# Attention and mixer: whole-array score matmuls, values in four pieces, the exponential one tile ahead of the copy

### What is the reference?

```python
def attention(q, k, v):                     # 4 batches, 8 heads, 1152 rows, 64 columns
    q = q.reshape(B, H, S // 2, 2, D).mean(axis=3)          # 576 pooled queries a head
    scores = (q @ k.transpose(0, 1, 3, 2)) / sqrt(D)
    attn = exp(scores - scores.max(-1))
    return (attn / (attn.sum(-1) + 1e-9)) @ v

x = attention(q, k, v).transpose(0, 2, 1, 3).reshape(4, 576, 512)
h = x.transpose(0, 2, 1) @ U @ V            # over the 576 rows, rank 32
u = x + h.transpose(0, 2, 1)
out = u + relu(u @ w_ch1) @ w_ch2           # 512 -> 2048 -> 512
```

### What was edited?

- A head's keys now lie in 128 rows, high parts in 64 and low parts in the other 64, and the queries' parts are held twice. Each bank of scores is the sum of a matmul with the queries' high part and one with their low part, over all 128 rows; the product low by low is added with them. A tile has six matmuls (the ninth tile, which holds queries of both heads, twelve). The keys come from memory at 128 x 1152 for each head instead of 128 x 768.
- The values of the pair before come in four pieces, in the steps 1, 3, 5 and 7. The transposed blocks that ScalarE copies have a second buffer.
- ScalarE takes the exponential of tile t + 1 before the copy of tile t's transposes.
- u_ab lies over the raw keys and is loaded in the last pair.

```diff
@@ -56,7 +56,9 @@
         v_ab = whole.enter_context(nc.sbuf_tensor("v_ab", [P, 2 * SQ], F32R))
         under_hidden = ExitStack()
 
-        u_ab = under_hidden.enter_context(nc.sbuf_tensor("u_ab", [P, NQT, 2, RR], F32))
+        k_raw_ab = under_hidden.enter_context(nc.sbuf_tensor("k_raw_ab", [P, 2, S], F32))
+        u_ab = k_raw_ab[:, :, :].rearrange("p x c -> p (x c)")[:, 0:NQT * 2 * RR] \
+            .rearrange("p (t n r) -> p t n r", t=NQT, n=2)
         trio = [whole.enter_context(nc.psum_tensor(f"trio{n}", [P, 3, BANK], F32)) for n in range(2)]
         solo = [whole.enter_context(nc.psum_tensor(f"solo{n}", [P, BANK], F32)) for n in range(2)]
 
@@ -84,14 +86,16 @@
             SLOTS = (4, 5)
             SLOT = [0, 2, 1, 3, 0, 3, 1, 4, 2]
             LATE_KTS = 6
-            k_raw = [sb(f"k_raw{x}", [P, 2 * C3]) for x in "AB"]
+            k_raw = [k_raw_ab[:, x, :] for x in range(2)]
             q_raw = [sb(f"q_raw{x}", [P, 2, SQ]) for x in "AB"]
             q_sum = [sb(f"q_sum{x}", [P, SQ]) for x in "AB"]
-            kT = [[[sb(f"kT{x}{p}_{h}", [P, 2 * C3], F32R) for h in ("hi", "lo")] for p in range(2)] for x in "AB"]
+            kT = [[sb(f"kT{x}{p}", [P, S], F32R) for p in range(2)] for x in "AB"]
             qT = [[[sb(f"qT{x}{p}_{h}", [P, QCOLS], F32R) for h in ("hi", "lo")] for p in range(2)] for x in "AB"]
             v_keys = [[sb(f"v_keys{x}{p}", [P, NKT, D]) for p in range(2)] for x in "AB"]
             probs = [sb(f"probs{n}", [P, S]) for n in range(2)]
-            pT = [sb(f"pT{w}", [P, 4, NKT, SLOTS[w], BLOCK]) for w in range(2)]
+            pT = [sb(f"pT{w}", [P, 4, LATE_KTS, SLOTS[w], BLOCK]) for w in range(2)]
+            pT_late = [[sb(f"pT_late{w}{p}", [P, 4, NKT - LATE_KTS, SLOTS[w], BLOCK]) for p in range(2)]
+                       for w in range(2)]
             stage = [sb(f"stage{w}", [P, 4, LATE_KTS, SLOTS[w], BLOCK]) for w in range(2)]
             oT = sb("oT", [P, SQ + HALF])
             v_ab_raw = q_raw[0]
@@ -126,8 +130,7 @@
             u_in, v_ab_in, v_ab_hi, v_ab_cut = sem("u_in"), sem("v_ab_in"), sem("v_ab_hi"), sem("v_ab_cut")
             sum_safe, inv_ready = sem("sum_safe"), sem("inv_ready")
 
-            VALUES_AT = {0: (0, 6, 9), 1: (0, 0, 2), 2: (0, 2, 4), 3: (0, 4, 6),
-                         4: (1, 6, 9), 5: (1, 0, 2), 6: (1, 2, 4), 7: (1, 4, 6)}
+            VALUES_AT = {1: [(0, 6, 9), (0, 0, 2)], 3: [(0, 2, 6)], 5: [(1, 6, 9), (1, 0, 2)], 7: [(1, 2, 6)]}
             COPY_AT = {3: 0, 7: 1}
             TURN_AT = 8
             ROUTES = [(0, 0), (2, 2), (1, 1), (3, 3), (0, 1), (2, 3), (1, 0), (3, 2),
@@ -155,9 +158,9 @@
                     return [(x, g * P + x * P)]
                 return [(0, MIX * P), (1, 0)]
 
-            def turned(t):
-
-                return (pT[half_of(t)][:, :, LATE_KTS:NKT, SLOT[t], :],
+            def turned(p, t):
+
+                return (pT_late[half_of(t)][p][:, :, :, SLOT[t], :],
                         ps_probs.rearrange("p (k a n) -> p a k n", k=3, a=4))
 
             def each_pair(eng, body):
@@ -194,10 +197,13 @@
                 for x in range(2):
                     sp.wait_ge(q_added[x], 1)
                     load_q(x, 1)
-                sp.dma_start(u_ab[:, :, :, :], moe_U).then_inc(u_in, 16)
 
                 def pair(m, p, first, last):
                     i = 2 * m + p
+                    if last:
+                        for x in range(2):
+                            sp.wait_ge(k_cut[x], PAIRS)
+                        sp.dma_start(u_ab[:, :, :, :], moe_U).then_inc(u_in, 16)
                     if not first:
                         move(i - 1, 1 - p, 1)
                     move(i, p, 0)
@@ -225,10 +231,10 @@
                 def cut_keys(x, j, p):
 
                     pool.wait_ge(k_in[x], 16 * (j + 1))
-                    nc.gpsimd.tensor_tensor(kT[x][p][0][:, :], k_raw[x][:, :], ones[:, :].broadcast_to([P, 2 * C3]), ALU.mult
+                    nc.gpsimd.tensor_tensor(kT[x][p][:, :], k_raw[x][:, :], ones[:, :].broadcast_to([P, S]), ALU.mult
                                             ).then_inc(k_hi[x], 1)
                     pool.wait_ge(k_hi[x], j + 1)
-                    nc.gpsimd.tensor_tensor(kT[x][p][1][:, :], k_raw[x][:, :], kT[x][p][0][:, :].bitcast(F32),
+                    nc.gpsimd.tensor_tensor(kT[x][p][D:P, :], k_raw[x][D:P, :], kT[x][p][D:P, :].bitcast(F32),
                                             ALU.subtract).then_inc(k_cut[x], 1)
 
                 def add_queries(x, j):
@@ -288,30 +294,12 @@
                         pe.wait_ge(q_cut[t], i + 1)
                     if not (begin and t < 2):
                         pe.wait_ge(probs_done, n - 1)
-                    n_tile = n
-                    heads = query_cols(t)
-                    hi_hi, hi_lo, lo_hi = (0, 0), (1, 0), (0, 1)
-                    lower = [(2, hi_hi, e) for e in range(len(heads))] + \
-                            [(0, term, e) for e in range(len(heads)) for term in (hi_hi, hi_lo, lo_hi)]
-                    upper = [(1, term, e) for e in range(len(heads)) for term in (hi_hi, hi_lo, lo_hi)] + \
-                            [(2, term, e) for e in range(len(heads)) for term in (hi_lo, lo_hi)]
-                    seen = {}
-                    for slot in range(len(upper)):
-                        for half, todo in enumerate((lower, upper)):
-                            if slot >= len(todo):
-                                continue
-                            c, (a, b), e = todo[slot]
-                            x, at = heads[e]
-                            rows = slice(half * D, (half + 1) * D)
-                            cols = slice(C3, 2 * C3) if c == 2 else slice(0, C3)
-                            seen[c] = seen.get(c, 0) + 1
-                            if c == 2 and seen[c] == len(heads) + 1:
-                                pe.wait_ge(third_begun, n_tile + 1)
-                            mm = pe.matmul(score_banks(p, t)[:, c, :], qT[x][p][a][rows, at:at + P],
-                                           kT[x][p][b][rows, cols], start=(seen[c] == 1),
-                                           stop=(seen[c] == 3 * len(heads)))
-                            if c == 2 and seen[c] == len(heads):
-                                mm.then_inc(third_begun, 1)
+                    parts = [(x, at, h) for x, at in query_cols(t) for h in range(2)]
+                    for c in range(3):
+                        for e, (x, at, h) in enumerate(parts):
+                            mm = pe.matmul(score_banks(p, t)[:, c, :], qT[x][p][h][:, at:at + P],
+                                           kT[x][p][:, c * C3:(c + 1) * C3],
+                                           start=(e == 0), stop=(e == len(parts) - 1))
                     mm.then_inc(scores_full, 1)
 
                 def turn_probs(i, p, t, first):
@@ -343,17 +331,18 @@
                     if lo == 0:
                         pe.wait_ge(moved[w][p], 256 * (m + 1))
                     for kt in range(lo, hi):
+                        at = pT[w][:, :, kt, :, :] if kt < LATE_KTS else pT_late[w][p][:, :, kt - LATE_KTS, :, :]
                         begin, end = kt == LATE_KTS, kt == LATE_KTS - 1
                         for x in range(2):
                             s = (2, 3)[w] * x
                             mm = pe.matmul(ps_out[x * D:(x + 1) * D, 0:2 * P].rearrange("p (a n) -> p a n", a=4),
                                            v_keys[x][p][:, kt, :],
-                                           pT[w][:, :, kt, s:s + 2, :].rearrange("p a s n -> p a (s n)"),
+                                           at[:, :, s:s + 2, :].rearrange("p a s n -> p a (s n)"),
                                            start=begin, stop=end)
                         for x in range(2) if w == 1 else ():
                             mm = pe.matmul(ps_out[x * D:(x + 1) * D, 2 * P:2 * P + HALF]
                                            .rearrange("p (a n) -> p a n", a=2), v_keys[x][p][:, kt, :],
-                                           pT[w][:, 2 * x:2 * x + 2, kt, 2, :], start=False, stop=end,
+                                           at[:, 2 * x:2 * x + 2, 2, :], start=False, stop=end,
                                            skip_group_check=True)
                     if hi == NKT:
                         mm.then_inc(early_used, 1)
@@ -387,12 +376,12 @@
                         ahead = (i, p, t + 1) if t < MID else (i + 1, 1 - p, 0)
                         if not (last and t == MID):
                             scores(*ahead, begin=first and t < MID)
+                        for piece in VALUES_AT.get(t, ()) if not first else ():
+                            values(m - 1 + p, 1 - p, *piece)
+                        if t == TURN_AT and not first:
+                            turn_out(i - 1)
                         if t == 0 and not first and not (isinstance(i, int) and i == 1):
                             turn_halves(i - 2)
```

(41 more changed lines are left out.)

### Where does the old version spend its time?

One profiled execution on the slowest core, in us unless ns is written; L12 is line 12 of the kernel. 1 busy time (PEld: TensorE's weight loads), 2 busy tenths in 40 slices (PEclk: granted clock), 3 DMA queues, 4 the chain that ended last, 5 costly groups with the idle time before them and its releaser, 6 DMA issues. The chain is left out here.

```text
span 891.8 us, 15630 instructions
## 1 busy us (share of the span) xinstructions
PE 861.2 (97%) x5888; PEld 678.8 (76%) x5888; DVE 436.8 (49%) x496; ACT 360.1 (40%) x671; POOL 297.0 (33%) x208
## 2 busy tenths in 40 slices
PE   4789999999999999999999999999999999999998
PEld 3566666766666766666657999999999999899997
DVE  5867877777877777878516213212212212212111
ACT  4656666666666666666414421111111111111110
POOL 3675775555775555770037520000000000000000
PEclk9999999999999999999999999999999999999999
DMA  5898888898888898985658000000000000001001
GB/s 203 221 240 223 221 221 210 239 257 219 230 210 223 233 252 226 228 218 136 154 169 285 1 1 36 1 1 36 1 1 35 0 0 35 0 0 35 1 0 36
DMA packets 47746, 112.31 MB, mean 126 GB/s; under 512 B 10336, under 2 KB 14432, under 8 KB 47712
## 3 DMA queue, kind: packets, MB, share of 16 engines
q1 hardware_dynamic: 34464, 73.30, 30.9%
q10 hardware_dynamic: 13248, 38.54, 15.8%
HBM read 50.46 MB, written 4.72 MB: 62 GB/s over the span
## 5 line engine op out<-in xcount | busy, mean ns | idle before, releaser
L540 DVE TENSOR_REDUCE neg_max<-trio 128x1 f32<-128x1152 f32 x144 | 194.3, 1349 | 70.5 <-PE trio L310 70.2
L854 DVE SCALAR_TENSOR_TENSOR hT<-trio,hT 128x384 fp32r<-128x384 f32 x96 | 53.6, 558 | 274.4 <-ACT hT L798 274.4
L431 ACT ACTIVATE probs<-trio,neg_max 128x1152 f32<-128x1152 f32 x144 | 175.4, 1218 | 20.3 <-DVE stage L550 12.4
L711 PE MATMUL trio<-w_hi,hT 128*128 128x512 f32 x576 | 179.1, 392 | 0.0
L798 ACT ACTIVATE hT<-trio 128x384 fp32r<-128x384 f32 x96 | 47.2, 491 | 306.3 <-PE trio L700 306.3
L349 PE MATMUL solo<-pT,v_keysA 128*64 128x256 f32 x576 | 160.9, 391 | 2.7 <-DMA pT<-stage 2.7
L349 PE MATMUL solo<-pT,v_keysB 128*64 128x256 f32 x576 | 160.9, 391 | 0.0
L550 DVE STREAM_TRANSPOSE stage<-probs 128x768 f32<-128x768 f32 x144 | 139.3, 968 | 25.1 <-DMA pT<-stage 24.9
L700 PE MATMUL trio<-uT_hi,w_hi 128*128 128x384 f32 x384 | 131.0, 341 | 0.0
L700 PE MATMUL trio<-uT_lo,w_hi 128*128 128x384 f32 x384 | 129.4, 337 | 0.0
L700 PE MATMUL trio<-uT_hi,w_lo 128*128 128x384 f32 x384 | 128.8, 335 | 0.0
(11 more groups left out here) (84 smaller groups left out, 1301.9 us busy)
## 6 DMA issues: line engine op xcount, KB each, us to landing
pT<-stage SPq DMA_DIRECT2D x256, 120.0 KB, 3.3
pT<-stage SPq DMA_DIRECT2D x256, 96.0 KB, 5.1
w_raw<-in_moe_w_ch_dram SPq DMA_DIRECT2D x16, 512.0 KB, 9.7
q_rawA<-in_q_dram ACTq DMA_DIRECT2D x14, 576.0 KB, 6.3
q_rawB<-in_q_dram ACTq DMA_DIRECT2D x14, 576.0 KB, 7.2
k_rawA<-in_k_dram ACTq DMA_DIRECT2D x16, 384.0 KB, 7.3
k_rawB<-in_k_dram ACTq DMA_DIRECT2D x16, 384.0 KB, 7.2
v_keysA<-in_v_dram ACTq DMA_DIRECT2D x16, 288.0 KB, 3.8
```

The costliest lines, as they stand in the source:

```text
L431: nc.scalar.activation(probs[(p + t) % 2][:, :].rearrange("p (c n) -> p c n", c=3), score_banks(p, t), ACT.Exp, bias=neg_max[:, t:t + 1], ...
L540: nc.vector.tensor_reduce(neg_max[:, t:t + 1], score_banks(p, t), XY, ALU.max, negate=True).then_inc(max_ready, 1)
L711: mm = pe.matmul(ps_acc[:, n, :], hT[:, a, f % 2, n * P:(n + 1) * P], w2[b][:, f, :], start=(f == 0 and e == 0), stop=(f == NF - 1 and e = ...
L854: nc.vector.scalar_tensor_tensor(out=hT[:, 1, f % 2, :], in0=ps_h[:, f % 2, 0:C3], scalar=0.0, in1=hT[:, 0, f % 2, :].bitcast(F32), op0=AL ...
```

### How long did it take before?

| what | before |
|---|---|
| time, median of 3 runs | 897.56 us (897.01 to 900.3) |
| the profiled execution, its span | 893.62 us, 891.8 us |
| share of the span busy: TensorE, VectorE, ScalarE, GpSimd | 97%, 49%, 40%, 33% |
| from 200 to 300 us: TensorE, VectorE, ScalarE, GpSimd busy, transfers' share | 98.89, 78.22, 66.29, 63.55 us, 0.87 at 226 GB/s |
| from 100 to 400 us: tiles | 102, so 2.94 us a tile and 26.5 us a pair |
| ScalarE there: exponential, reading its sum, copy (mean of one) | 1,218 ns, 194 ns, 492 ns |
| ScalarE there: idle before the copies, released by TensorE | 70.4 us in 102 copies |
| VectorE there: idle before the maxima, and before the block transposes | 51.0 us (TensorE's scores), 14.9 us (the move from staging to pT) |
| VectorE there: normalising a pair, reciprocal of its sums | 680 ns, 172 ns |
| from 240 to 300 us: the transfers | 14.12 MB; 52.0% of 16 engines for the moves' queue, 37.7% for the loads' queue (6.24 MB) |

### What was predicted before the run?

TensorE, binding at 26.5 us a pair, was to fall to about 20, leaving the ring (23.5) and transfers (25.2) to bind. It expected 24.7 us, 1.8 less over fifteen pairs, 27 us less: 870 us, range 852 to 892.

### Faster or slower?

Run time went up by 6.7%.

The changed kernel took 959.63 us (median of 4 runs, 955.49 to 960.55) against 898.8 us before: ratio 1.0669, 95% interval 1.0632 to 1.0705. It is 61 us slower. The profiled execution took 955.49 us with a span of 953.7 us. The last transposes of the attention's result come at 519 us (459 before); the mixer behind them is as long as it was, within 2 us.

A forecast was written before the change was run, and what follows sets the result against it.

The forecast's parts named there:

- TensorE falls to about 20 us of work a pair. Then others bind.: In the attention, TensorE's work a pair of heads drops to about 20 us, so VectorE, the copy and transfers set the time.
- 1.7 us for more matmuls in the scores: In the scores, one slot more in most tiles and two in the ninth: 1.7 us a pair added.
- 3.2 us for handovers: On TensorE, of some 26 handovers a pair eight stay; 18 at 0.18 us go, 3.2 us saved.
- The forecast of 24.7 us a pair: In the attention, a pair of heads expected at 24.7 us, 1.8 us less over fifteen pairs: 27 us less.
- the prediction's own sum for the transfers: Transfers busy 23.8 us a pair, plus about 1.4 us for 0.39 MB of larger keys: 25.2 us.
- VectorE's chain: Exponential, copy, transposes, scores and VectorE's maximum in turn: with handoffs about 5.2 us in two steps, 23.5 us a pair.
- short steps and long ones average out: In a pair's nine steps, short steps now alternate with long ones; no size of its own was given.
- the 0.7 us that ScalarE no longer waits before each copy: On ScalarE, the exponential no longer waits for TensorE's transposes, which had cost 0.7 us before each copy.
- a ring: Exponential, copy, transposes, scores and maximum, each waiting for the one before: 4.6 us, with handoffs about 5.2 us in two steps.
- The way to slower that was named: Transfers make VectorE wait for its staging buffer, late copy holds TensorE: 0.5 us more a pair, 906 us; slower 0.07.

### Why was the prediction wrong?

It forecast 870 us, faster; the change took 959.63 us against 898.8 us. **The main cause is that TensorE still had nearly all its work, and two parts of the change made it wait: the values in four pieces, and ScalarE's exponential put ahead of what TensorE waits for at the start of each pair.** TensorE was busy for 26.1 us a pair of heads after the change and 26.2 us before; its idle time rose from 0.3 to 4.5 us a pair, and the pair from 26.5 to 30.7 us. Over some fifteen pairs that is about the 61 us. A pair is nine steps, 0 to 8, one for each tile of 128 queries.

The parts, measured one by one (medians, each against the kernel before that was timed beside it; that took 898.8 us beside the change and 895.8 to 896.0 us beside the others, so a difference between the change and another row is good to some 3 us):

| whole-array scores | four pieces | exponential ahead | us | above before |
|---|---|---|---|---|
| yes | no | no | 901.72 | 6 |
| no | no | yes (one run) | 921.72 | 26 |
| yes | no | yes | 928.52 | 33 |
| yes | yes | no | 942.33 | 47 |
| yes | yes | yes, but not at the pair's start | 922.58 | 27 |
| yes | yes | yes: the change | 959.63 | 61 |

- **The step that failed: "TensorE falls to about 20 us of work a pair. Then others bind."** The prediction's own terms gave another number: 26.5 us, plus 1.7 us for more matmuls in the scores, less 3.2 us for handovers (the time lost where TensorE goes from matmuls over the whole array to such over half of it, or back), is 25.0 us. The trace agrees with 25: 26.3 us of busy time in the pair traced, less 1.2 us lost to a low clock. The forecast of 24.7 us a pair lies below this and below the prediction's own sum for the transfers, 25.2 us. At 25 us TensorE has no slack, and each wait that a new order puts before it goes straight into the pair. The sums for VectorE's chain and the transfers, 23.5 and 25.2 us, left these waits out.
- **Four pieces instead of eight.** The prediction let short steps and long ones average out. Two things went against that. First, the four pieces took the values out of step 0, where they had filled TensorE's waits. All of TensorE's idle time in the changed kernel, 44.3 us from 100 to 400 us, is three waits: 36.0 us in step 0 and 8.3 us (0.83 us a pair) for a copy in the short step behind a long one. With the values back in eight pieces and TensorE's old order in step 0, and all else of the change kept, the waits in step 0 fell to 15.5 us, the low clock went, and the kernel took 928.52 us, 31 us less. Second, the long steps themselves cost time with ScalarE's old order. Scores are made one tile ahead, and in TensorE's order the next scores stand behind the values, so a piece of four or five blocks of 128 keys makes a step of 3.4 to 4.4 us, in which VectorE runs out of scores; in the short step after it TensorE waits for the exponential. With the whole-array scores and the old order, going from eight pieces to four cost 41 us (901.72 to 942.33): TensorE's idle time from 100 to 400 us rose from 9.3 to 44.3 us, 34.5 us of it waits for the exponential (3.3 with eight pieces).
- **The exponential ahead.** The prediction counted the 0.7 us that ScalarE no longer waits before each copy, and the copy behind the exponential as a term of a ring. It didn't look at step 0 of a pair, where two things for TensorE stand behind an exponential: the copy of tile 8's transposes, for which the transposes of the halves (the ninth tile's results, 64 queries of each head) wait 1.51 us, and the scaling of the halves, for which the transposes of tile 0 wait 2.05 us. Behind the idle stretch the granted clock was 0.50 and the scores 0.32 us apart, 1.2 us more a pair. With only the scaling put ahead of the exponential the kernel took 934.06 us, 26 us less; with the copy of tile 8 put ahead as well 922.58 us, 37 us less. In the other steps the new order helps with four pieces: the same kernel with the old order everywhere took 942.33 us, 20 us more. On the kernel before, the order alone cost 26 us (one run), and there the start of a pair is not all of it: of TensorE's waits from 100 to 400 us 14.0 us lie in step 0, and 9.5 us are for the copies of the values' results, which the new order also put behind an exponential.
- **Whole-array scores.** Here the mechanism and its size were right: the handover of transposes to scores fell from 0.48 to 0.30 us, the scores grew from 1.07 to 1.23 us, and a step stayed at 2.65 us. The Trainium skill, TensorEngine Tiling (Array Packing), section Key Properties, says that a change of tiling mode drains TensorE; the 0.18 us that went with one such change agrees. The whole-array scores with their larger keys and the second buffer, without the rest of the change, cost 6 us. That is idle time and not more matmuls: from 100 to 400 us TensorE's idle time rose from 3.6 to 9.3 us. It waited 3.4 us for the moves of the transposed blocks (0.4 before) and VectorE 25.9 us (14.9 before), at a transfers' share of 0.92 (0.88 before). This points to the larger keys in the transfers, but they were not tried apart.
- **The way to slower that was named**, transfers that make VectorE wait and a late copy that holds TensorE, with 906 us, was not it: in the changed kernel VectorE waited 0.1 us for the moves in 300. That mechanism shows only where the pair is shorter: with the scores alone, as above, and with the order at the pair's start put back, where VectorE waits 2.4 us a pair for its staging buffer. In one pair of that kernel, a wait of 2.93 us can be followed through the late maximum, exponential and copy to 1.29 us of TensorE's waiting, so part of the gain is taken there.

The parts don't add: 41 us for the pieces and 27 for the order, each on top of the 6 of the scores, would make 73, and 61 were measured; with four pieces the new order also takes away TensorE's waits for the exponential (34.5 us from 100 to 400 us). What eight pieces and the mended start together come to was not tried.

### What carries over to other kernels?

Before work is moved, count the engine that binds at its new total, and check the total against its own terms: an engine that keeps 25 of 26.5 us has no room for any new wait. With a lookahead of one tile, eight small pieces beat four large ones here in either order of ScalarE, by 31 and 41 us, though each piece costs a handover; and before a piece is taken out of a step, ask which waits it had filled. When an instruction is put ahead of others on an in-order engine, go through every step of the loop, the odd ones at its ends too, and ask who waits for what now stands behind it.

### What was not expected of the hardware?

A gap of some 4 us with four matmuls in it (255.2 to 259.36 us) was followed by 2.75 us at the lower clock (granted clock 0.50); in the pairs at 198 and 229 us the stretch behind the gap shows 0.50 and 0.51. The granted clock from 100 to 400 us was 0.94, and 1.00 again once the copy and the scaling stood ahead of the exponentials. The Trainium skill, TensorE: Matmul & The Clock Gate, section What's actually happening, says that the clock has these two levels and goes by how busy TensorE has been; the rows at 0.50 and 1.00 agree. The price here was 1.2 us beside 3.6 us of waiting, a third on top of the stall that caused it.
